# Where two small transposed blocks lie, and which engine makes the second pair's low part

## The edit

- `T_M0` (the transposes of the first score block of both heads) moves from the ring to bank 2, and `T_REST` to bank 3. These are banks of the scores of unit 2. The other eight units keep turns in banks 4 and 5. `T_M0` now waits until the maxima of its own pair have read bank 2, and the scores of the next pair's unit 2 wait until `T_M0` is emptied.
- GpSimd instead of VectorE makes the low part of q of pair 1.
- The natural-order q of pair 0 is loaded ahead of the transposed q of pair 1. ScalarE makes the phi parts of pair 0 and the gate's exponential ahead of the first exponentials of the scores.
- The phi parts of pair 2 move on ScalarE from the end of pair 0 to behind `T_M0` of pair 1; the second phi part of pair 3 moves to the end of pair 1. In every pair the exponentials of block 4 go ahead of the emptying of `T_REST`.
- On VectorE the first four maxima of pair 1 go ahead of the norms and row sums of pair 0, and the emptying of `T_M1` of pair 0 ahead of the gate.
- One warm-up matmul more (6 for 5).

```diff
-    WARM = 5
+    WARM = 6
...
+        RING = [T_M1, T_M20, T_M30, T_M21, T_M31, T_TAIL, T_PHI, T_ROW]
...
-        def ring(u):
-            return ps[:, 4 + u % 2, :]
+        def ring(u):
+            if u in RING:
+                return ps[:, 4 + RING.index(u) % 2, :]
+            return ps[:, 2 if u == T_M0 else 3, :]
...
         def emptied(p, u):
-            g = TURNS * p + u - 2
-            q, v = g // TURNS, g % TURNS
+            g = len(RING) * p + RING.index(u) - 2
+            q, v = g // len(RING), RING[g % len(RING)]
...
             load_k(1)
+            load_n(0)
             load_q(1)
...
-            load_n(0)
...
             high_q(1)
+            pool.wait_ge(hi_done, 3)
+            nc.gpsimd.tensor_tensor(qlo[1][:], q_raw(1), qhi[1][:].bitcast(F32), ALU.subtract).then_inc(second_low, 1)
...
-            act.wait_ge(b_in, 32)
-            nc.scalar.activation(gate[:, 0, :], braw[:], ACT.Exp, scale=-1.0).then_inc(gate_exp, 1)
...
-            for c in range(2):
-                exps(0, c)
             phi_part_1(0)
-            for c in range(2, 4):
-                exps(0, c)
             phi_part_2(0)
-            for c in range(4, NB):
+            act.wait_ge(b_in, 32)
+            nc.scalar.activation(gate[:, 0, :], braw[:], ACT.Exp, scale=-1.0).then_inc(gate_exp, 1)
+            for c in range(NB):
                 exps(0, c)
...
                 empty_first(p)
+                if p == 1:
+                    phi_part_1(2)
+                    phi_part_2(2)
                 if made_here < NPAIR:
                     phi_part_1(made_here)
                 empty_main(p, T_M20, 2, 0)
-                if made_here < NPAIR:
+                if made_here < NPAIR and p != 1:
                     phi_part_2(made_here)
...
+                if more:
+                    exps(p + 1, 4)
                 empty_rest(p)
                 empty_phi(p)
-                if more:
-                    exps(p + 1, 4)
...
-                if p == 0:
-                    phi_part_1(2)
-                    phi_part_2(2)
+                if p == 1:
+                    phi_part_2(3)
...
-            for c in range(4):
+            for c in range(NB):
                 maximum(0, c)
-            low_q(1)
-            for c in range(4, NB):
-                maximum(0, c)
+
+            dve.wait_ge(second_low, 1)
+            dve.sem_inc(lo_done, 1)
+            empty_second(0)
             dve.wait_ge(gate_exp, 1)
...
-                else:
-                    empty_second(0)
+                if more:
+                    for c in range(4):
+                        maximum(p + 1, c)
+                if p == 0:
                     norms(0, 0)
                     norms(0, 1)
                     rows(0, 0)
                     rows(0, 1)
-                if more:
-                    for c in range(4):
-                        maximum(p + 1, c)
...
+                if s == 2 and p:
+                    pe.wait_ge(ev_act, len(BY_ACT) * (p - 1) + BY_ACT.index(T_M0) + 1)
...
             def room(p, u):
-                if TURNS * p + u >= 2:
+                if u == T_M0:
+                    pe.wait_ge(s_read, NB * p + 5)
+                elif u == T_REST:
+                    if p + 1 < NPAIR:
+                        pe.wait_ge(s_read, NB * (p + 1) + 6)
+                elif p or RING.index(u) >= 2:
                     full, n = emptied(p, u)
                     pe.wait_ge(full, n)
```

More of the change, by code:

```diff
@@ L170, in build @@
         gate_step, gate_exp = sem("gate_step"), sem("gate_exp")
-        first_q = sem("first_q")
+        first_q, second_low = sem("first_q"), sem("second_low")
         hi_done, lo_done = sem("hi_done"), sem("lo_done")
```

## The program it belongs to

```python
scores = where(causal, -1e9, q @ k.T / sqrt(64))
a = exp(scores - max); a /= a.sum(-1) + 1e-9
local = a @ v
q_p = phi(q)                       # phi(x) = where(x > 0, x, exp(x) - 1) + 1
mem_out = (q_p @ M_prev) / (q_p @ z_prev + 1e-6)
g = sigmoid(beta)
x = g * mem_out + (1 - g) * local  # then x as 2304 x 512
h = x @ w_in1                      # 512 -> 2048
x = where(h >= 1, h, where(h <= -1, 0, (h + 1)**2 / 4)) @ w_out1
h = x @ w_in2
out = (h * sigmoid(h)) @ w_out2
```

## Where the time went without the edit

| | before |
|---|---|
| median of 3 runs, us | 999.15 |
| profiled execution, its own time, us | 1000.3 |
| its span, us | 998.2 |
| granted TensorE clock, mean | 0.999 |
| TensorE (PE) busy, us | 985.9 (99%) |
| VectorE (DVE) busy, us | 476.2 (48%) |
| ScalarE (ACT) busy, us | 382.4 (38%) |
| GpSimd (POOL) busy, us | 293.1 (29%) |

### Its profile

How to read it: one execution, slowest core, us unless ns; L and a number is a source line. 1 busy time by engine, 2 the same in 40 slices (tenths; PEclk the granted TensorE clock), 3 DMA queues, 4 the chain that set the end, 5 groups by cost and what they waited for, 6 DMA issues and landing times.

```text
span 998.2 us, 14061 instructions
## 1 busy us (share of the span) xinstructions
PE 985.9 (99%) x5466; PEld 815.1 (82%) x5466; DVE 476.2 (48%) x943; ACT 382.4 (38%) x831; POOL 293.1 (29%) x321
## 2 busy tenths in 40 slices
PE   8999999999999999999999999999999999999998
PEld 6677777778888888888888998888888888888897
DVE  6988888756434434443443664322322332222232
ACT  6788888733223322322322333322222232222232
POOL 6999999779300000000000599000000000000000
PEclk9999999999999999999999999999999999999999
DMA  6454555134200000000000244001000100100010
GB/s 199 142 150 144 154 152 145 62 86 118 62 0 1 1 1 1 1 1 1 0 1 1 60 132 116 1 1 43 1 1 1 42 1 1 43 1 1 1 43 22
DMA packets 38401, 48.10 MB, mean 48 GB/s; under 512 B 3264, under 2 KB 21696, under 8 KB 38336
## 3 DMA queue, kind: packets, MB, share of 16 engines
q1 hardware_dynamic: 38336, 47.20, 15.9%
HBM read 42.47 MB, written 4.72 MB: 47 GB/s over the span
## 4 chain that ended last, share of the span: by engine, by line
PE 92%; DVE 3%; POOL 3%; ACT 1%; issue 1%; DMA 0%; POOLq 0%; DVEq 0%
PE ps L969 26%; PE ps L970 26%; PE ps L971 26%; PE ps L902 4%; PE ps L847 3%; PE ps L822 3%; PE ps L921 1%; PE ps L834 1%; PE ps L895 1%; DVE glo L759 1%; PE ps L872 1%; DVE prob L632 1%; PE ps L888 1%; PE ps L881 1%; POOL phie L342 0%
## 5 line engine op out<-in xcount | busy, mean ns | idle before, releaser
L969 PE MATMUL ps<-xhi,W 128*128 128x512 f32 (+1 forms) x640 | 235.5, 368 | 0.0
L970 PE MATMUL ps<-xlo,W 128*128 128x512 f32 (+1 forms) x640 | 235.5, 368 | 0.0
L971 PE MATMUL ps<-xhi,W 128*128 128x512 f32 (+1 forms) x640 | 235.4, 368 | 0.0
L759 DVE TENSOR_TENSOR glo<-act_t,ghi 128x512 fp32r<-128x512 f32 (+1 forms) x160 | 119.8, 749 | 223.6 <-ACT ghi L557 223.6
L557 ACT CAST ghi<-act_t 128x512 fp32r<-128x512 f32 (+1 forms) x160 | 92.5, 578 | 235.2 <-PE ps L971 212.4
L969 PEld LDWEIGHTS ps<-xhi,W 128*128 128x128 f32 x640 | 120.7, 189 | 20.8
L317 POOL CAST W<-stage 128x512 fp32r<-128x512 f32 x64 | 47.5, 742 | 306.1 <-PE ps L971 301.1
L970 PEld LDWEIGHTS ps<-xlo,W 128*128 128x128 f32 x640 | 120.6, 188 | 20.4
L971 PEld LDWEIGHTS ps<-xhi,W 128*128 128x128 f32 x640 | 120.6, 188 | 20.1
L549 ACT ACTIVATE act_t<-act_t,half_col 128x512 f32<-128x512 f32 (+1 forms) x80 | 54.5, 681 | 188.1 <-DVE act_t L752 188.1
L969 PE MATMUL ps<-ghi,W 128*128 128x512 f32 (+1 forms) x320 | 118.1, 369 | 0.2
(11 more groups left out here) (109 smaller groups left out, 1344.0 us busy)
## 6 DMA issues: line engine op xcount, KB each, us to landing
stage<-in_moe_w_in SPq DMA_DIRECT2D x32, 256.0 KB, 2.8
stage<-in_moe_w_out SPq DMA_DIRECT2D x32, 256.0 KB, 2.6
vn<-in_vN SPq DMA_DIRECT2D x16, 320.0 KB, 4.7
qraw<-in_qT SPq DMA_DIRECT2D x15, 320.0 KB, 3.3
qn<-in_qN SPq DMA_DIRECT2D x16, 288.0 KB, 4.3
zb<-in_zN SPq DMA_DIRECT2D x32, 144.0 KB, 3.9
out_x<-ostage SPq DMA_DIRECT2D x17, 256.0 KB, 2.0
kraw<-in_kT SPq DMA_DIRECT2D x15, 288.0 KB, 2.9
```

What stands on the lines that cost most here:

```text
L759: nc.vector.tensor_tensor(glo[:, f % SLOTS, 0:TN[tile]], a, ghi[:, f % SLOTS, 0:TN[tile]].bitcast(F32), ALU.subtract).then_inc(glo_done, 1)
L969: nc.tensor.matmul(dst, w_lo_, x_hi_, start=first, stop=False)
L970: nc.tensor.matmul(dst, w_hi_, x_lo_, start=False, stop=False)
L971: return nc.tensor.matmul(dst, w_hi_, x_hi_, start=False, stop=last)
```

## Timing with the edit

The edit hardly moved the run time (-0.46%).

| | before | after |
|---|---|---|
| median, us | 999.73 (5 runs) | 994.73 (5 runs) |
| lowest to highest, us | 998.79 to 1000.3 | 992.84 to 996.81 |
| ratio, 95% interval | | 0.9954 (0.9936 to 0.9972) |
| profiled execution, its own time and span, us | 1000.3, 998.2 | 996.5, 994.3 |
| dense layers begin, us | 205.72 | 201.81 |

The kernel is faster by 5.0 us, 0.5%. The profiled spans differ by 3.9 us, and so do the starts of the dense layers: all of it lies in the attention. The profiled run of the kernel after (996.5 us) is one of its two longest, and it is 1.8 us above the median.

A forecast was written before the change was run, and what follows sets the result against it. TensorE was taken to bound the kernel. From 999.15 us, 5.2 for the steady pairs' waits, 1.0 for the first pairs and 0.5 for the last left 992.5, raised to 993.2 for GpSimd waits; range 990.2 to 997.0 us.

The forecast's parts named there:

- TensorE bounds the attention, and what the attention gains reaches the end: In the attention TensorE hardly idles and the dense layers follow without a break, so gains there pass to the end.
- The first block's wait: In a steady pair, transposes wait until ScalarE empties the first block; removing this saves about 0.3 us a pair, about 4 us.
- the small unit's wait: In steady pairs, loads wait for VectorE's copy, 3.7 us in all; a third, some 1.2 us, was counted as gain.
- GpSimd's slack: In the steady pairs, GpSimd's spare time should just bear the shorter pair.
- 0.7 us set aside for waits: Some of the attention's gain turns into waits for GpSimd, so the forecast was 993.2 instead of 992.5 us.
- The head: The reordered first pairs of the attention: 1.3 us gained, less about 0.3 for the warm-up, so 1.0 us.
- the longer warm-up: At the kernel's start, the longer warm-up costs about 0.3 us of the first pairs' gain.
- The last pair: At the attention's end, where nothing else fills the waits, the change gains 0.5 us.
- Phi parts behind pair 1's block: In the first pairs GpSimd waits for pair 2's phi parts, giving 1002 us; chance of slower by over 0.2% 0.05.

## Review

### Why the prediction was right, and where it was not

The forecast was 993.2 us, range 990.2 to 997.0, faster; measured were 994.73 us, faster by 5.0 us. The main cause: the first transposed block and the small unit no longer take turns with the eight others in two PSUM banks, so TensorE waits for two copies less in each of 16 pairs, and a pair without a weight split takes 11.29 us for 11.81. With the banks changed alone the kernel took 995.02 us (999.97 before, in the same comparison); with everything but the banks, 999.23 us.

- *TensorE bounds the attention, and what the attention gains reaches the end.* Right. The dense layers begin 3.91 us earlier in the profile, the span ends 3.9 us earlier, and the dense layers take 792.5 us in both.
- *The first block's wait costs about 0.3 us a pair.* Right, a little too large, where nothing else binds: with that block alone moved a pair fell from 11.81 to 11.56 us, and the nine transposes from 1.29 to 1.04 us, where 0.95 had been reckoned.
- *Two thirds of the small unit's wait are hidden, leaving about 0.1 us a pair.* Wrong, mis-sized: the small unit's bank is worth 0.27 us (11.56 to 11.29). Its loads had waited 3.7 us in 14 pairs, 0.26 each, and most of it was real: with the first block's bank changed alone, the second half of the small unit started 0.21 us later behind the tail's scores than with both banks changed (0.86 for 0.65 us), and the matmuls with the values 0.23 us later. Only 0.11 us of it shows at the unit's first matmul.
- *GpSimd's slack just bears the shorter pair, with 0.7 us set aside for waits.* Wrong in every second pair. The two banks are worth 0.52 us in a pair without a weight split, but only 0.19 in one with it (11.96 to 11.77). With the second half of the split moved to the next pair, all pairs took 11.4 us, two together fell from 23.07 to 22.79 us, and the kernel took 991.51 us. Unbounded, 0.52 us a pair would have made 5.7 us in the 11 pairs from pair 3 to pair 14; 3.60 us came, 0.33 a pair, where 5.2 us over 13 pairs, 0.40 each, were forecast. Of the 2.1 us that are missing, five pairs with a split account for 1.65. A late load that GpSimd waited 0.53 us for made one pair 0.54 us longer (12.31 for 11.77): an engine without slack passes on a single late load as well.
- *The head brings 1.0 us.* Wrong in sign in the profile: at pair 3 the changed kernel is 1.10 us late. In the medians it can't be told from nothing (994.73 us with the head and the banks, 995.02 with the banks alone, 999.23 with the head alone). The mechanism was partly right, since without the banks the same head was 1.74 us early at pair 3; in the changed kernel GpSimd started the row factors 0.92 us sooner, and the wait of 1.69 us for the first block of pair 1 went. Missed was that in pair 0 the scores of pair 1 now wait until the first block has left their bank, 1.60 us, and that TensorE's granted clock fell to half behind this wait. So pair 1's first block came late, the phi parts behind it too, GpSimd waited 1.08 us for them, the small unit waited 2.42 us for GpSimd, and the clock fell once more. With the first block of pair 0 emptied earlier and the phi parts left where the change puts them, the clock stayed at 1.00, GpSimd did not wait for them, the small unit waited 0.34 us, and the kernel was 1.83 us early at pair 3 (993.76 us). With the phi parts put back instead, in a run with the clock at 1.00, it was 1.58 us early there (993.52 us). That is 2.68 us better than the changed kernel, but 1.52 us of it was there before this edit acts (small unit of pair 0 at 20.01 for 21.53 us), 0.37 of them ahead of the fall of the clock and 1.15 behind it. How much of the remaining 1.16 us is the phi parts' and how much the second fall of the clock, no run here separates. The 0.3 us set aside for the longer warm-up rested on no row: in the changed kernel's profile TensorE began the first scores at 6.21 us for 6.16, after a wait of 0.45 us for VectorE, and with the head alone at 6.56 us.
- *The last pair gives 0.5 us.* Too small: from pair 14's small unit to the dense layers it took 14.62 us for 16.03, 1.41 us less. It holds a steady pair's 0.5 us and the two waits of 0.35 and 0.43 us at the end, for the copy of a transposed block that VectorE made just before the small unit, and for the emptying of the small unit itself, both of which are gone.
- *Phi parts behind pair 1's block could make the kernel slower.* The wait came, as said, but in one pair at full size, and only where that block was itself late; the later gain was there, so the time did not turn.

That the time came out 1.5 us from the forecast is in part luck. The small unit's bank and the last pair gave more than was counted, the pairs with a weight split and the head less.

Most of the spread between the changed kernel's runs goes with the clock: with a mean granted clock of 1.0 it took 992.84 us, with 0.998 994.07 and 994.73, with 0.997 996.5 and with 0.994 996.81. What makes it fall is open. The Trainium skill, "TensorE: Matmul & The Clock Gate", section "What's actually happening", has two clock states, half and full, and puts the fall behind idle time of TensorE. The trace agrees so far that both stretches at half clock come behind waits, of 1.60 and 2.42 us. But in the kernel before TensorE waited 1.69 us, and with the phi parts put back 1.16 us in the place of the first, with no fall behind either, while with the banks alone changed the clock fell behind a wait of 1.44 us. No run here gives the rule that parts them.

### What to carry to other kernels

In a ring of two PSUM banks each unit waits until the unit two before it is copied out. Two units moved to banks that are idle at that time took 0.52 us out of a pair of 11.81 here. A weight load's short wait in every turn, 0.26 us here, was paid almost in full although the matmul engine showed as 99% busy; count the distance between starts, not busy time. Before counting a gain per turn, see whether another engine's work fits into the shortened turn in every turn, and not on average: spreading GpSimd's work evenly was worth 1.3 to 1.7 us at the same clock, more than the head's whole reordering was meant to bring. Where a unit moves into another bank, the next user of that bank has to wait for it: here that cost 1.60 us in the first pair, where the order of work is another, and nothing like it later.

### What was not expected of the hardware

- The granted clock of TensorE fell in some runs and not in others of one kernel. In the profiled run of the changed kernel the pair of 512-column score matmuls took 0.63 us at the low clock and 0.39 to 0.42 at the full one, and the runs with mean clocks of 1.0 and 0.997 differ by 3.7 us. In the kernel before, runs with a mean of 0.998 were no slower than those with 1.0 (998.55 to 1000.47 and 998.97 to 1000.38 us), so what a fall costs depends on where it falls. In the profile of the kernel before, the first pairs of 512-column score matmuls took 0.63 us as well (8.56 to 9.98 us), though the granted clock of that stretch reads 1.00. With the banks alone changed these matmuls took 0.39 to 0.40 us. Both kernels began the scores of pair 1 at nearly the same time (12.91 and 12.86 us), so the slow start left no trace further on.
- A VectorE instruction stretches by the time that it overlaps one of GpSimd's. The low part of k, 128 x 576, took 0.76 us at its shortest, 1.12 at the median and 1.65 at the longest in the kernel after. It took 0.78 us where it began 0.17 us before the end of GpSimd's product of phi(q) and z, 1.12 us where it was 0.50, and 1.65 us where it was 1.04: each time it ended 0.6 us after that product. The Trainium skill, "GPSIMD Engine Reference", section "1. Specifications", says that both share interfaces to SBUF and contend where VectorE reads two SBUF inputs; this instruction reads two, and the trace agrees.
